# Slot table formed on chip by one-hot products in place of record scatters, and the copy of the fifth product moved

### What does this kernel compute?

```python
def reference(q, k, v, moe, moe2):                  # q, k, v: (4, 8, 576, 64)
    ret = (q @ k.T / 8) * Dmat                      # causal decay, one gamma per head
    x = merge_heads(ret @ v)                        # 2304 x 512
    xn = x / rms(x) * rms_g
    x = (silu(xn @ w_gate) * (xn @ w_val)) @ w_out  # hidden 1536
    logits = x @ moe2_w_gate                        # 8 experts
    e = argmax(logits); p = softmax(logits)[e]
    s = sigmoid(x @ moe2_w_output_gate)[e]
    return p * s * (relu(x @ w1[e]) @ w2[e])        # hidden 1024, for each token its own expert
```

### Which lines change?

Slots are numbered through all blocks instead of region by region, so the number of a slot's column (14 blocks of 3 groups, 42 columns) and its row (112) are one-hot vectors on the chip. The token number in two parts and the gate's inverse in three bf16 parts are multiplied into the column vector, and `match_ids` and a new `match_rest` sum them over all tokens on PE; `take_table` puts token numbers and gates of all blocks into two tiles. The scatters of records, the table in memory, its filling with padding and the loads of records are gone; a block's records are copied by POOL from the two tiles. The gates' parts and three of the five products with the column vector are made by POOL in `gate_columns`. Apart from this, in the second and third block of the dense layer the fifth product of the first step is made ahead of the first product, and in the first two steps of all ACT copies the fifth product ahead of the four high halves (`high_S`).

```diff
-REGION = -(-TOK // SLOTS) * SLOTS
 MAXB = (TOK + EXPERTS * (SLOTS - 1)) // SLOTS
 PLAN = 16
-TABLE = EXPERTS * REGION + SLOTS
-PER_REGION = REGION // SLOTS
+NCOL = MAXB * GROUPS
+PARTS_ID, PARTS_GATE = 2, 3
+NPART = PARTS_ID + PARTS_GATE
+CENTRE = (GROUP - 1) / 2
...
-            sp.dma_start(table, c_pad).then_inc(s_pad, 16)
...
                 nc.gpsimd.tensor_scalar(col[:, 3, :], col[:, 3, :], 1.0, None, ALU.add).then_inc(s_gates, 1)
                 pool.wait_ge(s_gates, EXPERTS + 1)
-                pool.wait_ge(s_const, 16 * (NCONST + 3))
-                nc.gpsimd.tensor_tensor(rec[:, :, 1].bitcast(F32), col[:, 4, :], col[:, 3, :], ALU.mult).then_inc(s_gates, 1)
-                pool.wait_ge(s_rank, 1)
-                nc.gpsimd.tensor_scalar(slot_i[:], col[:, 5, :], 1.0, None, ALU.add).then_inc(s_gates, 1)
-                pool.wait_ge(s_gates, EXPERTS + 3)
-
-            def scatter_records(tiles):
-                for t in tiles:
-                    pool.indirect_dma_start(
-                        out=table, out_offset=bass.IndirectOffsetOnAxis(ap=slot_i[:, t:t + 1], axis=0),
-                        in_=rec[:, t, :], in_offset=None,
-                        bounds_check=TABLE - 1, oob_is_err=False).then_inc(s_scat, 16)
+                nc.gpsimd.tensor_tensor(col[:, 6, :], col[:, 4, :], col[:, 3, :], ALU.mult).then_inc(s_gates, 1)
+
+            def gate_columns():
+
+                pool.wait_ge(s_recip, 1)
+                for i in range(PARTS_GATE):
+                    part_i, rest_i = gate_partB[:, :, i], col[:, 6 if i % 2 == 0 else 7, :]
+                    nc.gpsimd.tensor_copy(part_i, rest_i).then_inc(s_gcol, 1)
+                    if i < PARTS_GATE - 1:
+                        pool.wait_ge(s_gcol, 2 * i + 1)
+                        nc.gpsimd.tensor_tensor(col[:, 7 if i % 2 == 0 else 6, :], rest_i, part_i, ALU.subtract).then_inc(s_gcol, 1)
+                        pool.wait_ge(s_gcol, 2 * i + 2)
+                pool.wait_ge(s_gcol, 2 * PARTS_GATE - 1)
+                pool.wait_ge(s_match, 1)
+                for i in range(PARTS_GATE):
+                    nc.gpsimd.tensor_tensor(id_colB[:, :, PARTS_ID + i, :], in_colB[:],
+                                            gate_partB[:, :, i:i + 1].to_broadcast([P, TILES, NCOL]), ALU.mult).then_inc(s_gcol, 1)
...
-            AT_F = {5: range(0, 1), 6: range(1, 3), 7: range(3, 5), 9: range(5, 6)}
 
             for blk in range(BLOCKS):
                 n0 = blk * F1
@@ -704,23 +713,23 @@
                         gate_sums()
                     if last and f == 5:
                         gates()
-                        pool.wait_ge(s_pad, 16 * (FRESH + 1))
+                        pool.wait_ge(s_pad, 16 * FRESH)
+                    if last and f == 7:
+                        gate_columns()
                     if last and f == F1 - 4:
                         gather_first((0, 1))
                     if last and f == F1 - 3:
                         gather_first((2,))
-                    if last and f in AT_F:
-                        scatter_records(AT_F[f])
-            scatter_records(range(6, TILES))
-
-
-            def load_record(row):
-                pool.dma_start(rec_next[:], table[bass.ds(row, SLOTS), :].rearrange(
-                    "(p g) c -> p g c", g=GROUPS)).then_inc(s_rec, 16)
+
+
+            def next_record(j):
+                columns = bass.ds(j * GROUPS + GROUPS, GROUPS)
+                nc.gpsimd.tensor_copy(rec_next[:, :, 0], tab_id[:, columns]).then_inc(s_rec, 1)
+                nc.gpsimd.tensor_copy(rec_next[:, :, 1].bitcast(F32), tab_gate[:, columns]).then_inc(s_rec, 1)
...
-            row = pool.value_load(plan[0:1, 1, 1:2], min_val=0, max_val=EXPERTS * REGION)
-            pool.wait_ge(s_scat, 16 * TILES)
-            load_record(row)
-            pool.dma_start(rec_cur[:], table[0:SLOTS, :].rearrange("(p g) c -> p g c", g=GROUPS)).then_inc(s_rec0, 16)
+            pool.wait_ge(s_tab, 4)
+            next_record(0)
             pool.wait_ge(s_ylate, 16 * FRESH)
             gather(0)
             with pool.Fori(1, nb) as j:
-                row = pool.value_load(plan[0:1, 1, bass.ds(j + 1, 1)], min_val=0, max_val=EXPERTS * REGION)
                 scatter(j)
                 hold(pool, s_cur, j + 1)
-                load_record(row)
+                next_record(j)
...
+                dve.wait_ge(s_lconst, 16 * 6)
+                counts = incl[:, :, TILES - 1].rearrange("p (o e) -> p o e", o=1).to_broadcast([P, EXPERTS, EXPERTS])
+                link(V.tensor_tensor(per_block[:], counts, counts_c[:, 0], ALU.is_gt))
+                link(V.tensor_reduce(firsts[:, 0, :], per_block[:].rearrange("p m e -> p e m"), AX.X, ALU.add))
+                link(V.tensor_tensor(per_block[:], firsts[:, 0:1, :].to_broadcast([P, EXPERTS, EXPERTS]), counts_c[:, 1], ALU.mult))
+                link(V.tensor_reduce(firsts[:, 1, :], per_block[:], AX.X, ALU.add))
                 link(V.tensor_tensor(work[:], incl[:], banks[:, COUNT, STARTS].rearrange("p (e t) -> p e t", e=EXPERTS), ALU.add))
+
+            def slots():
+
+                link(V.tensor_tensor(work[:], work[:], firsts[:, 1, :].rearrange("p (e o) -> p e o", o=1).to_broadcast(NTE), ALU.add))
...
-                link(V.tensor_scalar(rowR[:], col[:, 5, :], 1.0 / GROUPS, ROUND, ALU.mult, ALU.add))
+                link(V.tensor_scalar(rowR[:], col[:, 5, :], 1.0 / GROUP, ROUND, ALU.mult, ALU.add))
+                link(V.tensor_scalar(quotB[:, :, 0], rowR[:], ROUND, float(NCOL), ALU.subtract, ALU.min))
+                link(V.scalar_tensor_tensor(out=restB[:, :, 0], in0=quotB[:, :, 0], scalar=-float(GROUP), in1=col[:, 5, :],
+                                            op0=ALU.mult, op1=ALU.add))
+
+            wide = [P, TILES, NCOL]
+
+            def slot_columns():
+
                 dve.wait_ge(s_small, 4)
-                link(V.tensor_scalar(quotB[:, :, 0], rowR[:], ROUND, 2.0 * GROUP, ALU.subtract, ALU.min))
-
-            def slot_columns():
-
-                wide = [P, TILES, GCOLS]
-                link(V.scalar_tensor_tensor(out=rest[:, :, 0], in0=quotB[:, :, 0], scalar=-float(GROUPS), in1=col[:, 5, :],
-                                            op0=ALU.mult, op1=ALU.add))
-                link(V.tensor_tensor(in_col[:], col_no[:].to_broadcast(wide), rest[:].to_broadcast(wide), ALU.is_equal))
-                for part_no in range(2):
-                    V.tensor_tensor(id_colB[:, :, part_no, :], in_col[:], id_parts[:, :, part_no:part_no + 1].to_broadcast(wide),
-                                    ALU.mult).then_inc(s_match, 1)
+                V.tensor_tensor(in_colB[:], col_no[:].to_broadcast(wide), quotB[:].to_broadcast(wide), ALU.is_equal).then_inc(s_match, 1)
+
+            def id_column(part_no):
+
+                dve.wait_ge(s_match, 1)
+                V.tensor_tensor(id_colB[:, :, part_no, :], in_colB[:], id_parts[:, :, part_no:part_no + 1].to_broadcast(wide),
+                                ALU.mult).then_inc(s_match, 1)
 
             def slot_match(third):
 
                 t = slice(third * THIRD, (third + 1) * THIRD)
                 V.tensor_tensor(in_rowB[:, t, :], row_noB[:].to_broadcast([P, THIRD, GROUP]),
-                                quotB[:, t, :].to_broadcast([P, THIRD, GROUP]), ALU.is_equal).then_inc(s_match, 1)
+                                restB[:, t, :].to_broadcast([P, THIRD, GROUP]), ALU.is_equal).then_inc(s_match, 1)
 
             def find_ids():
 
                 dve.wait_ge(s_idsum, 1)
                 ids = banks[0:GROUP, COUNT, IDS]
-                link(V.tensor_copy(id_low[:], ids[:, GCOLS:GCOLS + GROUPS]))
+                link(V.tensor_copy(id_low[:, 0:GROUPS], ids[:, NCOL:NCOL + GROUPS]))
                 V.scalar_tensor_tensor(out=first_ids[:], in0=ids[:, 0:GROUPS], scalar=float(P),
-                                       in1=id_low[:], op0=ALU.mult, op1=ALU.add).then_inc(s_ids, 1)
+                                       in1=id_low[:, 0:GROUPS], op0=ALU.mult, op1=ALU.add).then_inc(s_ids, 1)
+
+            def gate_inverse():
+
+                dve.wait_ge(s_gates, EXPERTS + 2)
+                V.reciprocal(col[:, 6, :], col[:, 6, :]).then_inc(s_recip, 1)
+
+            def take_table():
+
+                dve.wait_ge(s_idsum, 2)
+                ids = banks[0:GROUP, COUNT, IDS]
+                link(V.tensor_copy(id_low[:], ids[:, NCOL:2 * NCOL]))
+                V.scalar_tensor_tensor(out=tab_id[:, 0:NCOL], in0=ids[:, 0:NCOL], scalar=float(P),
+                                       in1=id_low[:], op0=ALU.mult, op1=ALU.add).then_inc(s_tab, 1)
+                V.tensor_reduce(tab_gate[:, 0:NCOL], ids[:, PARTS_ID * NCOL:].rearrange("p (i c) -> p c i", i=PARTS_GATE),
+                                AX.X, ALU.add).then_inc(s_tab, 1)
...
                 if (f, half) == (4, 0):
+                    slots()
+                if (f, half) == (4, 1):
                     slot_rows()
```

(140 more changed lines are left out.)

36 lines of the change are left out of this document (5 added, 31 removed).

### What did one profiled run look like?

The page is one execution under the profiler, slowest core; times in us unless marked ns, Lnnn a source line. Parts: engine busy times, 40 slices in busy tenths (PEclk is TensorE's granted clock), DMA queues, the critical chain, the costliest instruction groups (busy, mean ns, idle before and its releaser), DMA issues.

```text
span 820.7 us, 15180 instructions
## 1 busy us (share of the span) xinstructions
PE 786.9 (96%) x5091; PEld 698.3 (85%) x5091; DVE 462.8 (56%) x813; ACT 436.3 (53%) x853; POOL 439.6 (54%) x437
## 2 busy tenths in 40 slices
PE   7998899999999999999999999959999999999995
PEld 6887798997889999788999968848888888888884
DVE  3589665674646667443666635624545455545453
ACT  3576655564665556466555434523554545545543
POOL 3589986796758889674788427840122112221221
PEclk9999999999999999999999999979999999999998
DMA  9984432122312142221224021535455455564452
GB/s 340 321 277 132 158 130 73 52 91 97 114 35 67 62 155 91 73 62 35 65 65 154 26 77 65 138 62 157 146 159 186 153 174 165 165 195 146 157 187 85
DMA packets 49164, 104.47 MB, mean 127 GB/s; under 512 B 7681, under 2 KB 8963, under 8 KB 48614
## 3 DMA queue, kind: packets, MB, share of 16 engines
q1 hardware_dynamic: 43734, 92.18, 35.0%
q0 software_dynamic: 4944, 10.96, 4.6%
q10 hardware_dynamic: 432, 0.63, 0.2%
HBM read 94.29 MB, written 11.97 MB: 129 GB/s over the span
## 4 chain that ended last, share of the span: by engine, by line
PE 83%; POOL 6%; ACT 2%; DMA 2%; DVE 2%; issue 2%; another core or an unknown queue 1%; POOLq 0%; SPq 0%; ACTq 0%; DVEq 0%
PE banks L1682 9%; PE banks L1683 9%; PE banks L1684 9%; PE banks L1744 6%; PE banks L1746 5%; PE banks L1745 5%; PE banks L1912 5%; PE banks L1914 5%; PE banks L1913 5%; PE banks L1666 5%; PE banks L1668 5%; PE banks L1667 5%; POOL AL L587 2%; PE banks L1781 2%
## 5 line engine op out<-in xcount | busy, mean ns | idle before, releaser
L1682 PE MATMUL banks<-BH,AH 128*128 128x384 f32 x504 | 170.6, 338 | 3.9 <-ACT p_m L1333 2.7
L1684 PE MATMUL banks<-BH,AL 128*128 128x384 f32 x504 | 168.5, 334 | 0.0
L1683 PE MATMUL banks<-BL,AH 128*128 128x384 f32 x504 | 168.5, 334 | 0.0
L1682 PEld LDWEIGHTS banks<-BH,AH 128*128 128x128 f32 x504 | 94.6, 188 | 11.3 <-issue 5.0
L587 POOL TENSOR_TENSOR AL<-s_ab,AH 128x1024 fp32r<-128x1024 f32 x36 | 88.6, 2462 | 25.0 <-ACT AH L1287 25.0
L1683 PEld LDWEIGHTS banks<-BL,AH 128*128 128x128 f32 x504 | 94.7, 188 | 0.1
L1684 PEld LDWEIGHTS banks<-BH,AL 128*128 128x128 f32 x504 | 94.6, 188 | 0.0
L1744 PE MATMUL banks<-dH,hidH 128*128 128x512 f32 x216 | 85.6, 396 | 1.7 <-DVE hv L927 0.9
L738 POOL DMA_INDIRECT out<-yo,rec_cur x24 | 23.1, 964 | 116.1 <-ACT yo L1533 113.6
L1746 PE MATMUL banks<-dH,hidL 128*128 128x512 f32 x216 | 84.3, 390 | 0.0
L1745 PE MATMUL banks<-dL,hidH 128*128 128x512 f32 x216 | 84.3, 390 | 0.0
(11 more groups left out here) (200 smaller groups left out, 1673.7 us busy)
## 6 DMA issues: line engine op xcount, KB each, us to landing
wraw<-w_moe SPq DMA_DIRECT2D x168, 256.0 KB, 2.7
wraw<-w_moe SPq DMA_DIRECT2D x36, 512.0 KB, 3.6
vr<-v_rows SPq DMA_DIRECT2D x15, 320.0 KB, 4.9
qt<-q_t SPq DMA_DIRECT2D x16, 288.0 KB, 5.4
kt<-k_t SPq DMA_DIRECT2D x15, 288.0 KB, 4.1
kr<-k_rows SPq DMA_DIRECT2D x16, 256.0 KB, 3.5
hid<-w_out_t SPq DMA_DIRECT2D x3, 1024.0 KB, 9.2
y_rows<-y_sb SPq DMA_DIRECT2D x4, 768.0 KB, 6.7
```

The source lines that it names most:

```text
L1682: mm(to, wh, bh, start=first and k == 0, stop=False, skip_group_check=True)
L1683: mm(to, wh, bl, start=False, stop=False, skip_group_check=True)
L1684: i = mm(to, wl, bh, start=False, stop=k == 1, skip_group_check=True)
```

### How fast was the old version?

| what | value |
|---|---|
| time, median of 3 runs | 823.65 us (823.45 to 825.19) |
| profiled execution | 822.32 us, span 820.7 us |
| PE busy | 786.9 us, 96% |
| DVE, ACT, POOL busy | 462.8, 436.3, 439.6 us |
| POOL L587, subtraction of 128x1024 | 2462 ns each |
| chain that ended last | PE 83%, POOL 6%, ACT 2%, DMA 2%, DVE 2% |

### Did it help?

The kernel now needs 1.4% less time.

The changed kernel took 812.95 us (median of 4 runs, 810.76 to 813.25) against 824.10 us of the kernel before in the same comparison: a ratio of 0.9858, 95% interval 0.9837 to 0.9879. Its profiled execution took 812.89 us, with a span of 811.1 us.

A forecast was written before the change was run, and what follows sets the result against it. The prediction took PE (96% busy) to bound the kernel. Its terms, -6 -1 -2 +1.2 +1 = -7 us, gave 816.8 us, range 811.5 to 821.5.

The forecast's parts named there:

- its two gains: Scatters removed, -6 us of PE's wait for `yL` and -1 for the clock; fifth product's order, -2 us.
- its costs: Added matches on PE, +1.2 us, and PE's wait of about 1 us for a low half behind POOL's added products.
- The term of the scatters: Between third and fourth picked tile: without the 18 scatters, some 6 of 9.8 us go, plus about 1 at clock 0.50.
- The mechanism: At ACT's fourth `high_y`: semaphores long passed; ACT's next instructions probably queued behind tiny record packets and y stores, until 541.
- The forecast's reading: At ACT's 11.54 us idle time: something ACT needs, probably its next instructions, queued behind record packets and y stores.
- The fifth product's moves: At the four waits for `p_m5`, 2.7 us together: the new order should take away some 2 us.
- Added work: Matches on PE, 1.2 us more; POOL's products ahead of the eleventh down weight's low half, PE waits about 1 us.
- The match products: On PE: 12 of 84 and 18 of 126 to 210 columns should take about 2 us, 1.2 more.
- the 5.4 assumed: POOL's three products of 756 elements, about 1.8 us each; with small steps some 7 us.
- The strongest rival: ACT's wait belongs to stores and program place and stays; POOL's gate columns cost PE 3 us: 825.5 us; slower 0.09.

### Why was the prediction right, and where it was off?

The forecast was 816.8 us, 7 us faster, and 812.95 was measured, 11.2 us faster. The direction, the place of the gain and its cause (the record scatters) were right. The main cause of the outcome: while POOL issued the scatters by indirect DMA, ACT stood idle for 11.54 us ahead of the fourth high half of y (`yH`), and PE waited 9.8 us between its third and fourth picked tile; without the scatters the wait is gone. Leaving 12 of the 18 (the records of two thirds of the tokens) out of the kernel before took it to 810.24 us; adding 12 useless ones to the changed kernel took it back to 822.66. That the sum came within range is partly luck: its two gains were 2 us too high for the moves and 4.8 too low for the scatters, its costs were 1.5 us too low, and 2.2 us at the end were not in it.

**The term of the scatters was too small: 6 of 9.8 us, plus 1 for the clock, were forecast; 11.8 us came.** The forecast let the y stores keep ACT waiting until 534 to 536. With all scatters kept and the six stores left out, the idle time stayed at 10.22 us and the kernel took 822.01 us; so the stores had next to nothing to keep, and the whole wait went. On top of 9.8 us some 2 us came from products that had run at the granted clock of 0.50 after the pause and now run at full clock.

**The mechanism was named wrongly.** It was said that the semaphores (the counters on which one engine waits for another) that ACT needs had long been passed, and that ACT lacked its next instructions, queued behind packets. The trace's own record of the semaphore that counts PE's picked tiles, the one ACT waits for there, says otherwise (its five increments, us from the span's start):

```
before  541.43  541.52  541.62   545.54  547.41
after   535.14  536.37  537.60   538.85  540.08
```

PE's first three picked tiles began at 529.21, 530.51 and 531.75 us before, and the last product of the first tile at 530.36, but their increments are recorded together at 541.4 to 541.6, 2 us after POOL had ended issuing its last scatter (539.45), and ACT started at 541.51. After, an increment comes about 0.3 us after the last product of each tile has begun. So the wait the trace could not name was one for PE. Not every semaphore was late. In the kernel with the last 12 scatters held back by 15 us, PE's count of an up step reached ACT some 9 us late (product begun at 546.36, copy at 555.74), while DVE started 0.04 us after the end of ACT's instruction that it waited for. The late ones seen are PE's. SyncE was slow in the same time: between 530.4 and 537.8 us its small register instructions often came 0.7 us apart, where 0.1 to 0.3 us is usual after the change; so more than one kind of work was held up. Nor is it a queue of DMA packets: 12 direct DMAs of the same records from the same queue kept the DMA engines fully busy (share 1.03) and cost nothing (811.29 us), and 12 indirect ones to the same rows took 822.74. The Trainium skill, DMA: Bandwidth & Descriptors, section SWDGE vs HWDGE vs iDMA, says that DMAs of the scalar, sync and gpsimd engines end on the same 16 DMA engines and interleave there. The forecast's reading leaned on such sharing. No run here tests the sharing itself, but with the DMA engines at a share of 1.03 nothing waited, so full DMA engines alone do not make the stall. By what way an indirect DMA holds up PE's counts stays open: no run took it apart further.

**The fifth product's moves: -2 us forecast, 0 measured.** Made alone in the kernel before they gave a ratio of 1.0000 (822.91 us). At the start of the second and third block the move gained 0.86 us each, more than the wait of 0.58 us shown there. The early copy in the first two steps took away a wait of 0.92 us and ran into the next one, for `g`, which stood at 1.00 us and is set by DVE's sums, which wait for POOL. The two short waits became one of 2.21 us, the granted clock then fell to 0.50, and the first eight up steps took 62.19 us instead of the 59.86 with the copy put back: 2.3 us lost. In the changed kernel with 12 scatters added, which has the same pause (2.23 us), the clock did not fall and these steps took 60.76 us; so 0.9 us are the waits' and 1.4 us the clock's, and those not in every execution. What the forecast left out: the wait taken away stood ahead of another with its own cause and only lengthened that one, and the longer pause cost clock. The Trainium skill, TensorE: Matmul & The Clock Gate, section What's actually happening, has the lower clock as the default that activity lifts; the traces agree as far as they go: full clock after two waits of about 0.9 and 1.0 us in all ten profiles that have them, half after one of 2.2 us in two profiles of three. With the early copy alone undone, the changed kernel took 810.62 us.

**Added work: +2.2 us forecast, +3.7 measured.** The match products were sized right (0.81 us for the 12, 1.39 for the 18, 0.29 for the first). POOL's three products took 4.60 us together, less than the 5.4 assumed, but held up two low halves, 0.81 us of PE each, and the change brought a third wait of 0.72 us two steps before the gate products. There POOL's six sums of `expv` took 3.34 us where they had taken 1.79, and two pairs of low halves 2.12 and 2.04 where they had taken 1.85 and 1.43, beside DVE's new one-hot operations; that DVE's operations slow them is argued from the overlap, not tested. With POOL's products split over two steps, and the early copy undone, the kernel took 809.14 us.

**The end: 0 forecast, -2.2 measured.** From POOL's last scatter of results to the end of the span it took 7.6 us before and 5.4 after. That was not foreseen (see the last section).

Sum of the traces: +0.75 us up to the last block's down half, +3.7, -11.8, -2.2 = -9.6 us of span. The medians differ by 11.2 us, since the profiled execution of the kernel before was among its faster ones (822.32 us, median 824.10). The strongest rival, by which the stall belongs to the stores or to its place in the program and stays (825.5 us), fell: without the stores the stall stayed, without the scatters it went.

### What carries over to other kernels?

Where an engine idles and the trace can't name the releaser, ask which indirect DMAs are being issued at that time before blaming bandwidth: here PE's count of finished tiles reached ACT some 11 us late beside them, and moving them only moved the stall (820.97 us when 12 of them were held 15 us longer). The trace's record of the semaphore itself shows such a delay. Replacing 18 small scatters by one-hot products on TensorE cost 3.7 us, the slower work of POOL and DVE included, and brought 14 us. The six scatters spread over earlier steps made no stall: with these alone the kernel before took 810.24 us. Whether that is because they were few or because they were spread was not tested. When two waits of TensorE stand close together, take away both or neither: to take away the first alone here only lengthened the second, and the longer pause cost clock in two profiles of three.

### What did the runs show of the hardware?

- Indirect scatters of 128 records of 8 B, issued every 1.28 us by GpSimd, held up the semaphore increments of TensorE's products: idle times of ScalarE of 11.54 us (13 scatters from 523 us on), 3.30 us (7 of them), 0.79 us as in the changed kernel (1). With 12 direct DMAs of the same bytes in place of 12 scatters: 0.81 us.
- The end of the program was longer by about 0.082 us for each DMA that GpSimd had issued, direct or indirect. From the issue of the last scatter of results to the end of the span: 5.4 us with 51 DMAs (after), 6.4 with 63 (after with 12 added), 6.6 with 66 (12 scatters left out), 7.1 with 72 (six left out), 7.6 with 78 (before, and also with 12 made direct). 27 DMAs fewer are 2.2 us.
- A pause of TensorE of 2.2 us was followed by 3.4 us at half clock in two profiles and by full clock in a third, at the same place of the program; the difference was 1.4 us of time.
